# Copy order on ScalarE, one-hots by two compares, and a second PSUM slot for the first head's scores, in a clustered attention and MLP kernel

## What was changed

ScalarE's order becomes output copy, then transposed q and k (it was the other way). The one-hots for q (inverted) and k are made by two compares of half the width each, `not_equal` and `is_equal`, instead of one compare and then a scale of the q half by a second instruction that waited for the first. The large factor now comes from the identity that transposes the one-hots: 2^50 on each side instead of 2^100 on one. The score tiles of the first head that block -1 computes alternate between `ps_s` and the tile `ps_w[0]`.

```diff
-FAR = float(2.0 ** 100)
+FAR_ROOT = float(2.0 ** 50)
...
                 if fixed - back < -3:
-                    eng.wait_ge(centroids_low, 4)
+                    if pos % 4 < 2:
+                        eng.wait_ge(centroids_low, 4)
                     return
...
+        def score_slot(fixed, t):
+
+            return ps_w[0] if fixed == -1 and t % 2 == 0 else ps_s
...
-                if number != 0 or ts:
+                if fixed == -1:
+                    if number != 0 or ts >= 2:
+                        pe.wait_ge(scores_cut, NT * h + ts - 1)
+                elif number != 0 or ts:
                     pe.wait_ge(scores_cut, NT * h + ts)
+                slot = score_slot(fixed, t)
                 for j in range(2):
-                    pe.matmul(ps_s[:, j, 0:HALF], q1[:, s, ts * P:(ts + 1) * P],
+                    pe.matmul(slot[:, j, 0:HALF], q1[:, s, ts * P:(ts + 1) * P],
                               k1[:, s, j * HALF:(j + 1) * HALF], start=True, stop=False)
                 for j in range(2):
-                    last = pe.matmul(ps_s[:, j, 0:HALF], q2[0:D + NC, s, ts * P:(ts + 1) * P],
+                    last = pe.matmul(slot[:, j, 0:HALF], q2[0:D + NC, s, ts * P:(ts + 1) * P],
...
-                pe.wait_ge(mask_made, n + 3)
+                pe.wait_ge(mask_made, 2 * (n + 3))
...
                 exp(0)
+                output()
                 qk_high()
-                output()
                 masks()
...
-            dve.tensor_copy(ident_r[:, :], ident[:, :]).then_inc(ident_rounded, 1)
+            dve.tensor_scalar(ident_r[:, :], ident[:, :], FAR_ROOT, None, ALU.mult).then_inc(ident_rounded, 1)
...
-                    dve.tensor_scalar(two(sf[:, ts % 2]), ps_s[:, :, 0:HALF], MASKED, None, ALU.min, ALU.min,
+                    dve.tensor_scalar(two(sf[:, ts % 2]), score_slot(fixed, t)[:, :, 0:HALF], MASKED, None, ALU.min, ALU.min,
...
-                    dve.tensor_tensor(mskin[:, :, :].rearrange("p t (s c) -> p (t s) c", s=2),
-                                      ramp[:, :].unsqueeze(1).to_broadcast([P, 2 * NT, NC]),
-                                      m2[:, :].unsqueeze(2).to_broadcast([P, 2 * NT, NC]),
-                                      ALU.is_equal).then_inc(one_hots_made, 1)
-                    dve.wait_ge(one_hots_made, n + 3)
-                    dve.tensor_scalar(mskin[:, :, 0:NC], mskin[:, :, 0:NC].bitcast(F32), -FAR, FAR, ALU.mult, ALU.add)\
-                       .then_inc(mask_made, 1)
+                    first = m2[:, :].rearrange("p (t s) -> p t s", s=2)
+                    for s, same in ((0, ALU.not_equal), (1, ALU.is_equal)):
+                        dve.tensor_tensor(mskin[:, :, s * NC:(s + 1) * NC],
+                                          ramp[:, :].unsqueeze(1).to_broadcast([P, NT, NC]),
+                                          first[:, :, s:s + 1].to_broadcast([P, NT, NC]),
+                                          same).then_inc(mask_made, 1)
```

More of the change, by code:

```diff
@@ L184, in build @@
         assignment_first = sem("assignment_first")
-        one_hots_made = sem("one_hots_made")
         mask_made = sem("mask_made")
```

## What the kernel has to compute

```python
q_assign = argmax(einsum('bhsd,hcd->bhsc', q_n, c_n))   # and k_assign with k_n; all rows normalized
mask = q_assign[:, :, :, None] == k_assign[:, :, None, :]
scores = scale * (q @ k.T)
scores = where(mask, scores, -1e9); scores -= max(scores)
attn = exp(scores); attn /= sum(attn) + 1e-9
x = (attn @ v)                                     # -> 1536 tokens x 512
h = x @ w_in                                       # 512 -> 2048
x = where(h >= 1, h, where(h <= -1, 0, (h + 1)**2 / 4)) @ w_out
xn = x / sqrt(mean(x*x) + 1e-6) * rms_g
out = (silu(xn @ w_gate) * (xn @ w_val)) @ w_out2  # 512 -> 1536 -> 512
```

## Baseline

| what | value |
|---|---|
| median of 3 runs | 878.82 us (878.28 to 886.99) |
| span of the profiled execution | 883.6 us |
| PE busy | 832.1 us (94%) |
| DVE busy | 537.6 us (61%) |
| ScalarE busy | 356.9 us (40%) |
| GpSimd busy | 212.4 us (24%) |
| attention | until about 308 us of the span |

### Its profile

How to read it: one execution, slowest core, us unless ns; L and a number is a source line. 1 busy time by engine, 2 the same in 40 slices (tenths; PEclk the granted TensorE clock), 3 DMA queues, 4 the chain that set the end, 5 groups by cost and what they waited for, 6 DMA issues and landing times.

```text
span 883.6 us, 12428 instructions
## 1 busy us (share of the span) xinstructions
PE 832.1 (94%) x4231; PEld 702.9 (80%) x4231; DVE 537.6 (61%) x863; ACT 356.9 (40%) x618; POOL 212.4 (24%) x150
## 2 busy tenths in 40 slices
PE   4899989998998899999999989999999999999997
PEld 3788888887887778888888868878888888888886
DVE  3598998988987667544334477675344544363333
ACT  3487787787777622232223212232114211141111
POOL 0112333232337479400000047772000000000000
PEclk9899999999999999999999999999999999999999
DMA  5658654564451071000000123240000000010001
GB/s 119 149 128 208 149 125 99 127 135 111 98 123 26 19 225 46 1 1 0 0 0 0 28 80 107 72 143 0 1 1 35 13 0 0 0 47 0 0 0 48
DMA packets 64961, 54.46 MB, mean 62 GB/s; under 512 B 29600, under 2 KB 52128, under 8 KB 64928
## 3 DMA queue, kind: packets, MB, share of 16 engines
q1 hardware_dynamic: 64928, 54.05, 24.6%
HBM read 27.30 MB, written 3.15 MB: 34 GB/s over the span
## 4 chain that ended last, share of the span: by engine, by line
PE 61%; DVE 3%; issue 1%; ACT 1%; ACTq 0%; DVEq 0%
PE ps L618 22%; PE ps L596 14%; PE ps L585 14%; PE ps L629 11%; DVE gl L975 1%; DVE vb L967 1%; ACT tb L745 1%; DVE gb L971 0%; DVE xr L953 0%; PE ps L490 0%; PE ps L461 0%; DVE xsl L932 0%; DVE ub L967 0%; DVE xr L1025 0%; PE ps L603 0%
## 5 line engine op out<-in xcount | busy, mean ns | idle before, releaser
L618 PE MATMUL ps<-xsh,w2h 128*128 128x512 f32 x288 | 112.0, 389 | 0.0
L618 PE MATMUL ps<-xsl,w2h 128*128 128x512 f32 x288 | 112.0, 389 | 0.0
L618 PE MATMUL ps<-xsh,w2l 128*128 128x512 f32 x288 | 112.0, 389 | 0.0
L836 DVE TENSOR_SCALAR_CACHE_REDUCE sf<-ps 128x768 f32<-128x768 f32 x96 | 91.3, 952 | 33.6 <-PE ps L450 32.7
L745 ACT ACTIVATE tb<-ps,half 128x512 f32<-128x512 f32 x48 | 33.1, 690 | 189.4 <-PE ps L585 189.4
L666 ACT ACTIVATE pbuf<-sf,minn 128x768 f32<-128x768 f32 x96 | 89.7, 934 | 26.3 <-DVE sf L836 26.3
L845 DVE TENSOR_TENSOR ptl<-ps,pth 128x512 fp32r<-128x512 f32 x144 | 95.5, 682 | 5.6 <-ACT pth L656 5.6
L656 ACT ACTIVATE pth<-ps 128x512 fp32r<-128x512 f32 x144 | 84.4, 589 | 33.5 <-PE ps L474 20.0
L1000 DVE TENSOR_TENSOR tb<-ps,ub 128x512 f32<-128x512 f32 x36 | 24.9, 691 | 108.4 <-PE ps L618 108.3
L773 ACT ACTIVATE tb<-tb 128x512 f32<-128x512 f32 x36 | 22.8, 632 | 165.2 <-DVE tb L1000 165.2
L474 PE MATMUL ps<-ident,pbuf 128*128 128x128 f32 x576 | 86.5, 276 | 0.4 <-DVE ptl L845 0.4
(11 more groups left out here) (112 smaller groups left out, 1642.2 us busy)
## 6 DMA issues: line engine op xcount, KB each, us to landing
q<-atile SPq DMA_DIRECT2D x32, 192.0 KB, 3.7
k<-atile SPq DMA_DIRECT2D x32, 192.0 KB, 3.5
w1raw<-in_moe_w_in SPq DMA_DIRECT2D x16, 256.0 KB, 5.1
w1raw<-in_moe_w_out SPq DMA_DIRECT2D x16, 256.0 KB, 6.2
nat<-in_q SPq DMA_DIRECT2D x16, 192.0 KB, 3.7
nat<-in_k SPq DMA_DIRECT2D x16, 192.0 KB, 3.9
q<-btile SPq DMA_DIRECT2D x16, 192.0 KB, 3.2
k<-btile SPq DMA_DIRECT2D x16, 192.0 KB, 4.0
```

The costliest lines, as they stand in the source:

```text
L618: last = pe.matmul(bank(f % 2 * 2 + b), w[:, f, o:o + P], x[:, kt, :], start=(kt == 0 and i == 0), stop=(kt == KT - 1 and i == 2))
L836: dve.tensor_scalar(two(sf[:, ts % 2]), ps_s[:, :, 0:HALF], MASKED, None, ALU.min, ALU.min, accum_out=minn[:, s, ts:ts + 1]).then_inc(scor ...
```

## On the chip

The edit saved 2.6% of the run time.

| | median us | ratio to before |
|---|---|---|
| before | 881.03 (4 runs) | |
| after | 859.19 (4 runs, 856.85 to 861.13) | 0.9741 [0.9687, 0.9794] |

A forecast was written before the change was run, and what follows sets the result against it. The prediction saw DVE and PE working in turns in the attention part, with the dense part PE work and unchanged. From 878.8 us it took 2.5 us (start) and 3.3 us (heads): 873.0 us, range 865.5 to 878.5.

The forecast's parts named there:

- The loop over heads: One-hots per head: two thirds that the second compare is held by GpSimd, winning nothing; with the swap, 3.3 us in the mean.
- The swap alone gives about 0.1 us a head: Mask transposes, every head: output copy comes 0.88 us earlier, but the DVE finishes the mask only 0.1 us before that copy.
- Up to 0.8 us a head: One-hots in 13 heads: if the second compare passes before GpSimd starts, up to 0.8 us a head, 10 us.
- its good case: Loop over 13 heads: the second compare passes before GpSimd starts, winning up to 10 us.
- The second slot: First head's scores: the 0.96 us cut overlaps the next matmuls; half counted over five tiles, about 2.5 us kept.
- The strongest way to slower: Later transposed q and k plus two GpSimd-held compares cost 0.3 us a head net, 15 heads: 883 us; slower chance 0.04.

## Looking back

### Why the prediction was wrong

It forecast 873.0 us, a gain of 5.8 us against the 878.8 us it started from; the gain was 21.8 us (881.03 to 859.19 us).

**The loop over heads: mechanism seen, its outcome judged wrongly. This is the main cause.** The prediction saw that the DVE's second step on the one-hots took 0.91 us against 0.21 us at its shortest, and suspected GpSimd. It then gave two thirds to the case that a second compare would be held in the same way and win nothing, and put 3.3 us into the sum. (Its own figures, 1.3 us at two thirds and 10 us at one third, make 4.2 us.) In fact the second compare wasn't held: both together took 0.6 to 0.7 us, where the two old steps had taken 0.61 and 0.91 us, and the loop period fell from 17.26 to 16.33 us, 0.93 us a head, about 12 us over 13 heads. Swap and compares alone made the kernel 10.6 us faster (869.72 against 880.32 us). The cause is GpSimd's subtraction on v holding up the DVE. With the old two steps, and GpSimd told to start after them, the second step's median fell from 907 to 211 ns and the kernel took 870.05 us. With the new compares, but a wait between them, they lasted 1.5 to 1.6 us and the kernel was back at 880.82 us. So the edit works because the second compare stands directly behind the first and starts just before the subtraction does, 0.06 us in the head looked at. The old second step had to wait for the first and started 0.15 us after the subtraction (163.75 against 163.60 us).

The trace of the kernel before had a sign of this. GpSimd's operation before the subtraction ran from 163.00 to 163.51 us, and the first step, which takes 0.36 us at its shortest, from 163.11 to 163.72: it was stretched only by that operation. Then came a gap of under 0.1 us before the subtraction, and the question was only whether the next DVE instruction would be in line for it. The Trainium skill (page "SBUF — State Buffer", section "Who interferes with whom") says that a "DVE instruction with two SBUF inputs contends with a GpSimd instruction that reads SBUF", and, of a DVE instruction in a two-port mode, that whoever issues first gets the shared pair of ports for the whole instruction. By the same section a one-input `tensor_scalar`, as the old second step is, can run in such a mode. The traces agree: the 0.91 us step ended 0.06 us after the subtraction, and the subtraction took 1.06 instead of 1.00 us when a compare was ahead of it. The held instruction's time even comes out the same way each time: it ended its own shortest duration, less about 0.15 us, after the end of GpSimd's record (0.06 us for a shortest time of 0.21, 0.20 for 0.36, 0.11 for 0.26, 0.55 for 0.68).

**"The swap alone gives about 0.1 us a head": right.** With the swap alone the kernel took 879.32 against 880.32 us and 17.21 us a head, as kernels whose loop is unchanged do (17.21 to 17.26): no difference that can be told. PE's idle time of 0.86 us stayed and had another releaser, since the one-hots ended as late as the output copy. The later q and k cost nothing that could be seen.

**"Up to 0.8 us a head", if the second compare passes: a little low, for a reason in the same place.** With both edits it was 0.87 to 0.93 us. The compares alone shortened the loop by 0.50 to 0.55 us, while PE still waited 0.94 us for the output copy. The DVE's next cut of scores, for which PE waited too, came earlier: from the mask transposes to the next scores PE took 0.74 us instead of 1.30 to 1.38 us. The saving acted on two waits of PE, and the prediction counted the one at the mask transposes. Even its good case, 10 us from the loop, would have given 866.3 us, for the start was too small as well.

**The second slot: right mechanism, too small.** The prediction counted 2.5 us. Alone it gave 4.3 us (876.06 against 880.40 us), and its removal from the kernel after cost 4.2 us. The block that computes the first head's scores went from 14.6 us to 10.7 us with the slots alone. Part of this is the clock: from 35 to 40 us the granted share was 0.50 (1.2 GHz) in the kernel before and 1.00 (2.4 GHz) with slots. How much is overlap and how much is clock was not separated.

**Left out altogether: the relaxed wait at the start, 2.7 us.** It is two lines of the diff. In the kernel before, PE idled 2.58 us until the DVE had split the centroids, which the first transposes of q and k don't read. Relaxed alone, it moved these transposes from 9.24 to 6.5 us and didn't show in the medians (881.14 against 880.40 us). In the kernel with GpSimd's weight subtraction in pieces, putting the old wait back cost 2.7 us (858.92 against 856.27 us).

The sum by these terms is 10.6 + 4.2 + 2.7 = 17.5 us by medians. The traces give 20.2 us until the MLP starts, with 12 us from the loop. The medians also carry scatter of the first MLP block, which took from 269.9 to 281.1 us with unchanged code. Two repeated comparisons of the kernel after gave ratios of 0.978 and 0.977, about 20 us; the 2 to 3 us between this and the sum were not traced to one edit.

**The strongest way to slower,** two compares each held by a GpSimd operation, happened to the first compare only (0.6 to 0.7 us for the pair, 0.43 us where GpSimd was kept away), and no net loss came of it.

### What to carry to other kernels

When a small DVE instruction takes several times its shortest duration, look at what GpSimd does at that moment and where its operation ends. Independent DVE instructions placed directly behind each other, with no semaphore between them, can use a gap that a dependent pair misses. Here the margin was some 0.05 us, so it is safer to order GpSimd behind the critical DVE work, or to cut its long instructions into pieces: together that gave 8.7 us more, from 861.74 to 853.04 us. And read every line of a diff for waits: a condition in a helper was worth 2.7 us.

### What the runs showed of the hardware

- One GpSimd instruction can hold a DVE instruction for nearly its whole length: `gl` took 3.21 us instead of 0.68 us beside a 3.76 us subtraction, and a `TENSOR_SCALAR` of 96 elements took 0.91 us instead of 0.21 us beside one of 1.00 us. With the subtraction in pieces of 256 columns, 0.74 us each, a `gl` beside a piece took 1.20 us; the longest, 1.97 us, stood beside GpSimd's other step of 1.48 us.
- The first MLP block, with one and the same code, took 269.9 to 281.1 us in 15 traces. PE's waits for `gl`, and slow matmuls behind some of them, account for it: without these, every trace has 266.7 to 268.2 us. In the trace of 281.1 us PE waited twice for 2.9 us; behind the second wait a dozen matmuls took 0.63 us instead of 0.39 us, and the granted clock was 0.60 over the 5 us. GpSimd starts on a weight when the weight has landed, so the landing times probably decide what meets the DVE; no run tested that.
- PE's clock in the first 45 us differs between executions: in the kernel before the matmul pair fell back to 0.84 us for the tiles at 36.2 and 39.0 us, with the swap alone, where the start's code is the same, from 33.9 to 42.4 us. The granted clock of the stretch from 35 to 40 us was 0.50 in both. From 25 to 30 us it read 1.00, and the pair took 0.84 us all the same.
